# The order of scores and products with V in TensorE's program for an attention tile

**Profile.** How to read it: one execution, slowest core, us unless ns; L and a number is a source line. 1 busy time by engine, 2 the same in 40 slices (tenths; PEclk the granted TensorE clock), 3 DMA queues, 4 the chain that set the end, 5 groups by cost and what they waited for, 6 DMA issues and landing times.

```text
span 623.7 us, 9837 instructions
## 1 busy us (share of the span) xinstructions
PE 582.2 (93%) x3052; PEld 495.1 (79%) x3053; DVE 299.1 (48%) x688; ACT 253.0 (41%) x554; POOL 69.3 (11%) x126
## 2 busy tenths in 40 slices
PE   5898999925799999999999999999999999999995
PEld 4698899924588888888888888888888888888884
DVE  7566577666526522552246443444444334344431
ACT  4656667522514421451243333334333343333321
POOL 5530500002111110101000000002000002000002
PEclk9999999955899999999999999999999999999999
DMA  8795243026831631136105333334333333433301
GB/s 250 166 266 131 78 119 101 35 54 210 279 118 44 235 126 34 40 112 197 39 35 169 101 101 101 102 93 155 84 92 101 101 102 117 139 90 94 90 10 67
DMA packets 97771, 71.41 MB, mean 114 GB/s; under 512 B 33744, under 2 KB 82896, under 8 KB 97744
## 3 DMA queue, kind: packets, MB, share of 16 engines
q1 hardware_dynamic: 94544, 60.52, 33.1%
q0 software_dynamic: 3200, 10.55, 4.8%
HBM read 61.30 MB, written 9.75 MB: 114 GB/s over the span
## 4 chain that ended last, share of the span: by engine, by line
PE 84%; SPq 4%; DVE 4%; DMA 3%; ACT 2%; issue 1%; POOL 0%; DVEq 0%; POOLq 0%
PE bank L1145 11%; PE bank L1147 10%; PE bank L1146 10%; PE bank L1156 5%; PE bank L1158 5%; PE bank L1157 5%; PE bank L1091 4%; PE bank L1092 4%; PE bank L1093 4%; PE bank L903 4%; PE bank L1072 3%; PE bank L1071 3%; PE bank L1070 3%; PE bank L911 2%; PE bank L1079 2%; PE bank L938 2%
## 5 line engine op out<-in xcount | busy, mean ns | idle before, releaser
L1502 DVE TENSOR_TENSOR hid<-bank,sig 128x512 f32<-128x512 f32 x36 | 24.9, 692 | 138.0 <-PE bank L1147 138.0
L1145 PE MATMUL bank<-x_hi,w_hi_g 128*128 128x512 f32 x144 | 56.5, 392 | 0.0
L1147 PE MATMUL bank<-x_hi,w_lo_g 128*128 128x512 f32 x144 | 56.1, 389 | 0.0
L1158 PE MATMUL bank<-w_hi_o,hid_lo 128*128 128x512 f32 x144 | 56.0, 389 | 0.0
L1146 PE MATMUL bank<-x_lo,w_hi_g 128*128 128x512 f32 x144 | 56.0, 389 | 0.0
L1145 PE MATMUL bank<-x_hi,w_hi_v 128*128 128x512 f32 x144 | 56.0, 389 | 0.0
L1146 PE MATMUL bank<-x_lo,w_hi_v 128*128 128x512 f32 x144 | 56.0, 389 | 0.0
L1147 PE MATMUL bank<-x_hi,w_lo_v 128*128 128x512 f32 x144 | 56.0, 389 | 0.0
L1156 PE MATMUL bank<-w_hi_o,hid_hi 128*128 128x512 f32 x144 | 56.0, 389 | 0.0
L1157 PE MATMUL bank<-w_lo_o,hid_hi 128*128 128x512 f32 x144 | 56.0, 389 | 0.0
L665 ACT ACTIVATE probs<-probs,neg_max 128x184 f32<-128x184 f32 x96 | 42.2, 440 | 32.7 <-DVE neg_max L1267 32.5
(11 more groups left out here) (211 smaller groups left out, 1192.5 us busy)
## 6 DMA issues: line engine op xcount, KB each, us to landing
stage_g<-in_moe_w_gate_dram SPq DMA_DIRECT2D x36, 256.0 KB, 3.1
stage_v<-in_moe_w_val_dram SPq DMA_DIRECT2D x36, 256.0 KB, 3.7
stage_o<-in_moe_w_out_dram SPq DMA_DIRECT2D x36, 256.0 KB, 2.7
w_raw<-in_moe_w_dram SPq DMA_DIRECT2D x6, 1024.0 KB, 5.0
w_raw<-in_moe_w_dram SPq DMA_DIRECT2D x3, 2048.0 KB, 9.3
y_tokens<-y_cur POOLq DMA_DIRECT2D x13, 256.0 KB, 2.3
q_in<-in_q_dram SPq DMA_DIRECT2D x12, 256.0 KB, 3.1
k_raw<-in_k_dram SPq DMA_DIRECT2D x16, 192.0 KB, 3.7
```

Of the source, the lines that this page charges most:

```text
L1145: pe.matmul(bank[w][:, :], w_hi[u][w][:, cols], x2_hi[:, tg, kk, :], start=(kk == 0), stop=False)
L1147: last = pe.matmul(bank[w][:, :], w_lo[u][w][:, cols], x2_hi[:, tg, kk, :], start=False, stop=(kk == KD - 1))
L1158: last = pe.matmul(bank[2 + t][:, :], hid_lo[u][:, rows], w_hi[u][2][:, :], start=False, stop=stop)
```

**Starting point.**

- median of 3 runs: 627.17 us (627.13 to 627.65)
- the profiled execution, its own time: 625.36 us
- its span: 623.7 us
- PE busy: 582.2 us (93%)
- DVE busy: 299.1 us (48%)
- ACT busy: 253.0 us (41%)
- share of PE in the chain that ended last: 84%

**Task.**

```python
# attention: B, H, S, D = 2, 8, 768, 64; block 32, window 16
k_sum = k.reshape(B, H, nb, block, D).max(axis=3)
v_sum = v.reshape(B, H, nb, block, D).mean(axis=3)
scores_l = scale * np.matmul(q, k.transpose(0, 1, 3, 2))
mask_l = np.abs(pos[:, None] - pos[None, :]) < window
scores_s = scale * np.einsum('bhsd,bhnd->bhsn', q, k_sum) + np.log(block)
a = softmax(np.concatenate([np.where(mask_l, scores_l, -1e9), scores_s], -1))
attn = np.matmul(a, np.concatenate([v, v_sum], axis=2))
# x = attn as 1536 tokens x 512
# mixture: top-1 of 8 experts, relu(x @ w1[e]) @ w2[e], scaled by two gates
# MLP: (sigmoid(x @ w_gate) * (x @ w_val)) @ w_out
```

**Patch.** In each quarter `scores` is now issued behind `outputs` instead of ahead of it. The wait on `qt_ready` in the first quarter moves with it. Nothing else is changed; the programs of VectorE and ScalarE stay as they are.

```diff
@@ def tile(n, u, place=None, last=0, units={}), in for c in range(1, 5) @@
                     if last != 2 or c < 3:
                         turn_probs(g + 1, c + 1)
-                    if last != 2:
-                        if c == 1:
-
-                            pe.wait_ge(qt_ready, 2 * n + 4)
-                        scores(n + (c + 3) // 4, c + 3, (u + (c + 3) // 4) % 2)
                     if last != 2 or c < 4:
...
                         outputs(n + c // 4, g, c, (u + c // 4) % 2)
+                    if last != 2:
+                        if c == 1:
+
+                            pe.wait_ge(qt_ready, 2 * n + 4)
+                        scores(n + (c + 3) // 4, c + 3, (u + (c + 3) // 4) % 2)
                     if c == 1 and place != 0:
```

**Outcome.** Slower: a run takes 0.8% more time than it did.

The changed kernel takes 631.97 us (median of 4 runs, 631.39 to 633.53) against 627.15 us for the kernel before beside it (626.72 to 627.65): ratio 1.008, 95% interval 1.0061 to 1.01. That is 4.8 us slower. The profiled execution took 631.98 us, with a span of 630.4 us, against 625.36 and 623.7 us before; the profiled execution of the kernel before was 1.8 us quicker than that kernel's median, so the two traces lie 6.7 us apart, and the medians 4.8 us.

What follows compares the result with a forecast made beforehand. TensorE was taken to bound the attention tiles, busy all 35.00 us from 75 to 110 us. Border stalls of 3.6 us plus 0.62 us in the last tile sum to 4.2 us: about 631.2 us, range 628.7 to 633.5.

Steps and rivals of the forecast that it cites:

- TensorE waits 0.4 us for the scaled tile at each border: At the tile's border: 0.32 us to spare before, a stall of 0.4 us after, in about nine tiles, 3.6 us.
- The later turns of probabilities are safe: Behind the second scores: exponentials end 4.50 us after the first scores, delayed TensorE reaches that turn some 4.6 us after.
- Scores take 0.62 us wherever they stand: On TensorE at the border: scores counted at 0.62 us in the new order too, the chain between at 2.20 us.
- The fifth tile's border already waits for another reason and takes the stall in: At the fifth tile's border: an existing wait with another reason, so no stall of 0.4 us was counted there.
- Nothing else in the early tiles: Second and third quarters: scores have logits and q's transposition behind them; no cost counted beyond the border stalls and last tile.
- The last tile shows the shift whole, 0.62 us: In the last tile: no scores lie behind the border, so the whole 0.62 us of the shift shows.

**Why the prediction was right, and which of its steps missed.**

The forecast was 631.2 us in a range of 628.7 to 633.5; 631.97 us was measured, 0.8% slower than before. (Its 4.2 us added to the 627.17 us of the kernel before give 631.4, not 631.2.) **The main cause of the loss is the shift of the fourth quarter's scores**: VectorE's bias_max of those scores, its scaling of the tile and its next copy stand in one queue behind them, and at the tile's border, where TensorE transposes the finished tile, only 0.3 us had been to spare. With the fourth quarter's scores alone behind the products the kernel took 631.65 us against 626.42, and in the trace its attention tiles became 4.73 us longer, those of the full change 6.34 us.

- *TensorE waits 0.4 us for the scaled tile at each border* (2.20 us from the fourth quarter's scores to the tile's turn, 2.50 needed, in about nine tiles). The mechanism and the size are right, 0.39 us, but with two errors that cancel: TensorE takes 2.31 us, since scores behind products are dearer, and the turn starts 2.70 us behind the scores (2.55 to the scaled tile and 0.15 of hand-over, where 0.1 had been put). The count missed: six borders wait so and not nine, 2.3 us in place of 3.6. Taking 0.43 us of VectorE's work (an add and a reciprocal on the row sums) from behind those scores to ahead of them, with TensorE's order left as changed, removed the wait, and a tile went from 8.63 to 8.21 us. In the order before the same edit left the steady tile at 8.07 us. That pair shows the mechanism.
- *The later turns of probabilities are safe.* Right as the kernel stands: 0.2 us remain at the third quarter's turn. But the border was tighter than one wait: when the tile's turn was put one quarter later, waits for the exponentials (0.26 us) and for VectorE's copy (0.27 us) took its place and a steady tile took 8.84 us, against 8.63 with the turn left where it was and 8.07 with the same move in the order before (633.74 us for the whole kernel, in which about 3.5 us with the granted clock at 0.50 play a part too). Waits that run in parallel behind one late producer aren't cured by moving one of their consumers.
- *Scores take 0.62 us wherever they stand.* This step missed. Ahead of the products they take 0.62 us, behind them 0.68. With the logits, which follow the scores now and lose 0.06 us, a tile without any wait costs 8.21 us in place of 8.07, some 0.14 us a tile, or about 1.5 us in all.
- *The fifth tile's border already waits for another reason and takes the stall in.* Missed. That wait grew from 1.86 to 2.43 us; it was 2.48 us with the fourth quarter's scores alone behind the products and 1.82 us with only the others. It ends with VectorE's scaling too, behind ScalarE's copy of a block of keys, which stands behind the exponentials of the same shifted fourth quarter's scores. A wait absorbs a delay only if the delay isn't upstream of what ends it.
- *Nothing else in the early tiles.* Missed: two of the tiles that also prepare keys and values for the second batch lost 0.67 and 0.69 us through the scores of quarters one to three. With those alone shifted the kernel took 628.61 us against 626.42.
- *The last tile shows the shift whole, 0.62 us.* Right: its wait for the scaled tile went from 0.29 to 0.92 us.

Put together by the traces: 2.3 us at six borders, 0.6 at the fifth tile's, 0.6 in the last tile, 1.5 for the dearer order and 1.1 of waits in the two early tiles beyond it, 6.1 of the 6.3 us that the tiles lost. The forecast had 4.2. It counted too many of the border waits (1.3 us too much) and left out 3.2 us of other terms, and part of its nearness to the measured 4.8 us is luck. The medians moved by only 4.8 us. The kernel before varied from 623.94 to 628.43 us over 19 runs on one chip, and its profiled execution lay 1.8 us under its median; behind the attention the two traces agree within 0.2 us. Whether the true loss is nearer 4.8 or 6.3 us isn't settled: the interval of the ratio, 1.0061 to 1.01, reaches from 3.8 to 6.3 us.

Why VectorE doesn't simply do the reciprocal while it waits: in the changed kernel it idled 0.74 us ahead of the fourth quarter's bias_max, with the add and the reciprocal, whose inputs were ready, queued behind it. Placed ahead, they ran in that gap and the idle time fell to 0.42 us. The Trainium skill says in TensorE: Matmul & The Clock Gate, under "Architectural detail", that ScalarE and VectorE are strict FIFO. The trace agrees.

**What to carry to other kernels.**

Before moving a producer on a saturated engine, list every consumer that stands behind it in the other engines' queues, not only its own next stage, and compare each one's slack with the shift; here it was the border, where extra work joins the queue. Operations whose inputs are ready early belong ahead of a wait in an in-order queue: here the add and the reciprocal placed there were worth 0.26% (0.09 to 0.43%) in the original order and, by the traces, 3.4 us of tile time in the changed one. Last, test a wait by shortening its cause: moving its consumer can hand the time to the next wait.

**What the runs showed of the hardware that was not expected.**

The same four score matmuls took 0.68 us when products stood ahead of them, and 0.62 us with a turn of probabilities ahead. The 0.05 us lie between the starts of the first and the second of them, 0.21 us against 0.16. It is the neighbour ahead that counts. At the start of the kernel after, two groups of scores follow neither products nor a turn but the matmul that averages V, and they take 0.63 us, the first with a turn behind it:

```profile
14.88 2.11 PE L896 MATMUL bank<-v_pair,mean_w 128*128 128x512 f32 x4
16.83 0.79 PE L903 MATMUL bank<-k_all,q_t 128*128 128x184 f32 x4
17.46 0.50 PE L911 MATMUL bank<-ident,probs 128*128 128x128 f32 x3
```

In the tiles of the same trace scores behind products take 0.68 us whether a turn of probabilities, a transposition of keys or the logits follow, as long as TensorE doesn't wait. The logits show the same: 0.87 us behind products, 0.81 behind scores. The loads of the weights start differently: the first of a group starts 0.11 us ahead of the scores behind a turn (102.45 and 102.56 us in the kernel before) and 0.06 us behind products (101.14 and 101.20 us in the kernel after). The Trainium skill says in TensorE: Matmul & The Clock Gate, "Back-to-back issue gap", that the spacing of matmuls is set by the weight loads and the matmuls together. A cost that goes with a later load agrees with that; what in the products holds the load back no run here shows.
